# Local attention with sinks ahead of two feed-forward networks: queries in halves of 64, sinks in the second transpose, probabilities scaled on GpSimd

## What was changed

A block's queries are split in two halves of 64, which go to the two halves of TensorE's columns, so that a score matmul uses a quarter of the array. A half needs 196 keys: 128 in a first matmul and 68 (64 and the 4 sinks) in a second. So each head has 196 columns of probabilities for every block, the second transpose has 68 columns and brings the sinks with it, and the values come a second time in rows of 64 with the sinks' values beside them. GpSimd multiplies the probabilities with the inverse sums ahead of the transposes, in four instructions a group. The side transposes, their copies and the spreading of the inverse are gone. ScalarE copies the products out, two groups of steps lie between scores and transposes instead of one, and the ring of probabilities has 12 places instead of 6. VectorE builds the masks from two bands that GpSimd makes.

```diff
+def half_plan(n_blocks, sinks):
+
+    width = P + P // 2 + sinks
+    columns, key_at = list(range(sinks)), []
     for block in range(n_blocks):
...
+        key_at.append(len(columns))
+        columns += list(range(block * P, (block + 1) * P))
+        columns += list(range(sinks))
+    return width, key_at, columns
...
-    SEG, KEY_START, KEY_COLUMNS = paired_plan(NB, SINKS)
+    WIDTH, KEY_AT, KEY_COLUMNS = half_plan(NB, SINKS)
+    HALF = P // 2
...
-    T_LAG, D_LAG, S_LAG, V_LAG, X_LAG = 2, 2, 4, 4, 6
+    FIRST_KEYS = [(0 if i == 0 else KEY_AT[2 * i], KEY_AT[2 * i + 2] if i < 2 else KC) for i in range(3)]
+
+    D_LAG, T_LAG, V_LAG, X_LAG = 2, 4, 6, 6
...
+        def own_keys(b, h, i):
+            return raw[b][h * DH:(h + 1) * DH, KEY_AT[i]:KEY_AT[i] + P]
+
+        def tail_keys(b, h, i):
+            end = KEY_AT[max(i - 1, 0)] + P + SINKS
+            return raw[b][h * DH:(h + 1) * DH, end - TAIL:end]
+
+        def queries(b, h, i, half):
+            at = KC + i * P + half * HALF
+            return raw[b][h * DH:(h + 1) * DH, at:at + HALF]
 
...
+        def half_scores_at(k, h, half, lo, hi):
+            return psum[half * HALF:(half + 1) * HALF, 2 * h + k % 2, lo:hi]
...
+        def whole_T(k, h, half):
+            at = (k % 4 * 4 + 2 * h) * P + half * HALF
+            return probs_T[:, at:at + HALF]
+
+        def whole_T_of_both(k, h):
+            at, apart = (k % 4 * 4 + 2 * h) * P + HALF, 4 * P - HALF
+            return probs_T[:, at:at + 2 * apart].rearrange("p (k c) -> p k c", k=2)[:, :, 0:HALF]
+
+        def tail_T(k, h, half):
+            at = (k % 4 * 4 + 2 * h + 1) * P + half * HALF
+            return probs_T[0:TAIL, at:at + HALF]
...
+        def out_at(k, h, lo, hi):
+            return psum[h * DH:(h + 1) * DH, 6 + group_slot(k), lo * HALF:hi * HALF]
...
+                    sp.dma_start(half_values[b][:, :, :],
+                                 v_halves[b, bass.ds(it, 1), :, :].rearrange("a p n -> (a p) n")
+                                 .rearrange("p (n d) -> p n d", n=2 * NB)).then_inc(v_loaded[b], 16)
...
+            pool.memset(bands[:, :, :], 0.0).then_inc(setup, 1)
             pool.memset(identity[:, :], 0.0).then_inc(setup, 1)
-            pool.memset(masks[:, :, :], 0.0).then_inc(setup, 1)
...
-            def widen(it, k):
-                g = groups(it, k)
-                pool.wait_ge(inverted, g + 1)
-                if due(g - 1):
-                    pool.wait_ge(sides_ready, g - 1)
-                pool.sem_inc(widen_begun, 1)
-                pool.tensor_copy(inverse[:, group_slot(k), :, :].rearrange("p k (h d) -> p (k h) d", h=2),
-                                 denominator[:, group_slot(k), :, :].rearrange("p k h -> p (k h)").unsqueeze(2)
-                                 .to_broadcast([P, 4, DH])).then_inc(widened, 1)
+                               base=0, pattern=[[-1, P]], channel_multiplier=1).then_inc(setup, 1)
+            ordered += 1
+            pool.wait_ge(setup, ordered)
+            pool.nop().then_inc(bands_ready, 1)
+
+            def scale(it, k):
+                pool.wait_ge(inverted, groups(it, k) + 1)
+                pool.sem_inc(scale_begun, 1)
+                for j in range(2):
+                    for h in range(2):
+                        pool.tensor_scalar(probs_at(k + j, h), probs_at(k + j, h), denominator[:, group_slot(k), j, h:h + 1], None,
+                                           op0=ALU.mult).then_inc(scaled, 1)
...
+                act.activation(probs_T_at(k), transposed_at(k), ACT.Copy).then_inc(T_copied[0], 1)
+
+            def outs_to_x(it, k):
+                act.wait_ge(out_ready, groups(it, k) + 1)
+                flat = x_all[:, :, :].rearrange("p j t -> p (j t)")
+                at = (it + k // BODY) * TOKENS + PAIR(k) * SEQ + BLOCK(k) * P
+                act.activation(flat[:, at:at + 2 * P], outs_at(k), ACT.Copy).then_inc(x_copied, 1)
...
-            unrolled([once_a_group(S_LAG, sides_to_sbuf), once_a_group(0, first_exp), once_a_group(T_LAG, transposed_to_sbuf),
-                      once_a_group(0, last_exp), once_a_group(0, lambda it, k: first_exp(it, k + 1)),
-                      once_a_group(0, lambda it, k: last_exp(it, k + 1))], first_splits)
+            def exps_of_step(it, k):
+                for h in range(2):
+                    exps(it, k, h)
+
+            unrolled([once_a_group(0, exps_of_step), once_a_group(T_LAG, transposed_to_sbuf),
+                      once_a_group(0, lambda it, k: exps_of_step(it, k + 1)), once_a_group(X_LAG, outs_to_x)], first_splits)
+            transposed_to_sbuf(HEAD_PAIRS, -4)
             round_first_x(8, 9)
+            outs_to_x(HEAD_PAIRS, -6)
+            round_first_x(10, 11)
+            outs_to_x(HEAD_PAIRS, -4)
             transposed_to_sbuf(HEAD_PAIRS, -2)
-            round_first_x(10, 11)
-            sides_to_sbuf(HEAD_PAIRS, -2)
+            outs_to_x(HEAD_PAIRS, -2)
...
+            dve.memset(masks[:, :, :], 0.0).then_inc(masks_cleared, 1)
+
+            def masked_part(m, half, lo, hi):
+                dve.memset(masks[half * HALF:(half + 1) * HALF, m, lo:hi], MASKED).then_inc(masks_ready, 1)
+                return 1
+
+            def band_part(m, half, lo, band, first, n):
+                rows = slice(half * HALF, (half + 1) * HALF)
+                dve.tensor_copy(masks[rows, m, lo:lo + n], bands[rows, band, first:first + n]).then_inc(masks_ready, 1)
+                return 1
+
+            dve.wait_ge(masks_cleared, 1)
+            dve.wait_ge(bands_ready, 1)
+            made = 0
+            for m in range(MASKS):
+                if m:
+                    made += band_part(m, 0, 0, 1, 0, P)
+                    made += band_part(m, 1, P, 1, HALF, HALF)
+                else:
+                    made += masked_part(m, 0, 0, P)
+                    made += masked_part(m, 1, P, P + HALF)
+                made += band_part(m, 1, 0, 0, 0, P)
+                made += band_part(m, 0, P + SINKS, 0, 0, HALF)
+                if n_sink < SINKS:
+                    made += masked_part(m, 0, P + n_sink, P + SINKS)
+                    made += masked_part(m, 1, P + HALF + n_sink, WIDTH)
+            dve.wait_ge(masks_ready, made)
+            made += masked_part(0, 1, 0, n_sink)
+            made += masked_part(0, 0, P + SINKS, P + SINKS + n_sink)
+            if MASKS > 1:
+                made += masked_part(1, 0, 0, n_sink)
+            dve.wait_ge(masks_ready, made)
+
...
+                reused = steps(it, k) - PROBS_RING + 1
+                if due(reused):
+                    dve.wait_ge(transposed, reused)
                 dve.sem_inc(mask_begun, 1)
-                dve.tensor_tensor_reduce(out=probs[:, ring(k), 0:WIDTH[i], h], in0=scores_at(k, h, 0, WIDTH[i]),
-                                         in1=masks[:, MASK_OF[i], 0:WIDTH[i]], scale=-SCALE, scalar=3.0e38,
-                                         op0=ALU.add, op1=ALU.min, accum_out=neg_max[:, ring(k), h:h + 1]
-                                         ).then_inc(masked, 1)
+                dve.tensor_tensor_reduce(out=probs_at(k, h), in0=scores_at(k, h), in1=masks[:, min(i, MASKS - 1), :],
+                                         scale=-SCALE, scalar=3.0e38, op0=ALU.add, op1=ALU.min,
+                                         accum_out=neg_max[:, ring(k), h:h + 1]).then_inc(masked, 1)
...
-            def normalise(it, k):
-                dve.wait_ge(out_ready, groups(it, k) + 1)
-                token = PAIR(k) * SEQ + BLOCK(k) * P
-                flat = x_all[:, :, :].rearrange("p j t -> p (j t)")
-                at = (it + k // BODY) * TOKENS + token
-                dve.tensor_tensor(flat[:, bass.ds(at, 2 * P)], both_outs(), sides[:, group_slot(k), P:3 * P], ALU.mult
-                                  ).then_inc(x_copied, 1)
...
-            def sides_to_sbuf(it, k):
-                if group_slot(k):
-                    return
-                g = groups(it, k)
-                dve.wait_ge(sides_ready, g + 1)
-                if due(g - 1):
-                    dve.wait_ge(x_copied, g - 1)
-                at = 0 if CUT[BLOCK(k)] else P
-                dve.tensor_copy(sides[:, 0, at:3 * P], sides_at(at, 3 * P)).then_inc(sides_copied[0], 1)
...
-            unrolled([once_a_group(X_LAG, normalise), once_a_group(0, lambda it, k: mask(0, it, k)),
-                      once_a_group(0, lambda it, k: mask(1, it, k)), once_a_group(S_LAG, sides_to_sbuf),
-                      once_a_group(0, lambda it, k: mask(0, it, k + 1)), once_a_group(D_LAG, denominators),
-                      once_a_group(0, lambda it, k: mask(1, it, k + 1)), once_a_group(D_LAG, invert),
+            unrolled([once_a_group(0, lambda it, k: mask(0, it, k)), once_a_group(D_LAG, denominators),
+                      once_a_group(0, lambda it, k: mask(1, it, k)), once_a_group(D_LAG, invert),
```

(156 more changed lines are left out.)

107 lines of the change are left out of this document (31 added, 76 removed).

## The computation

```python
scores = scale * np.matmul(q, k.transpose(0, 1, 3, 2))
pos = np.arange(S)
is_sink = pos[None, :] < n_sink                     # n_sink = 4
rel = pos[:, None] - pos[None, :]
keep = is_sink | ((rel >= 0) & (rel < window))      # window = 128
scores = np.where(keep, scores, -1000000000.0)
a = np.exp(scores - np.max(scores, axis=-1, keepdims=True))
a = a / (np.sum(a, axis=-1, keepdims=True) + 1e-09)
attn_out = np.matmul(a, v)
x = attn_out.transpose(0, 2, 1, 3).reshape(B * S, H * D)
h = x @ w_in;  x = (h * np.clip(h + 3.0, 0.0, 6.0) / 6.0) @ w_out        # first network
h = x @ w_in2; y = (h * (1.0 / (1.0 + np.exp(-1.702 * h)))) @ w_out2     # second network
```

## Where the time went without the edit

| | |
|---|---|
| time, median of 3 runs | 605.78 us (605.13 to 606.45) |
| the profiled execution: time, span | 605.78 us, 604.0 us |
| TensorE matmul, weight load: busy in the span | 596.1 us (99%), 529.1 us (88%) |
| VectorE, ScalarE, GpSimd: busy in the span | 410.5 us, 273.4 us, 168.8 us |
| granted TensorE clock | 0.999 |
| first scores issued | 4.39 us |
| last scores of the attention loop issued | 86 us |

### Profiler output for the unedited kernel

One profiled execution on the slowest core, in us unless ns is written; L12 is line 12 of the kernel. 1 busy time (PEld: TensorE's weight loads), 2 busy tenths in 40 slices (PEclk: granted clock), 3 DMA queues, 4 the chain that ended last, 5 costly groups with the idle time before them and its releaser, 6 DMA issues.

```text
span 604.0 us, 11151 instructions
## 1 busy us (share of the span) xinstructions
PE 596.1 (99%) x4089; PEld 529.1 (88%) x4089; DVE 410.5 (68%) x813; ACT 273.4 (45%) x587; POOL 168.8 (28%) x180
## 2 busy tenths in 40 slices
PE   8999999999999999999999999999999999999997
PEld 6878779898898989999898989999898999989896
DVE  5778996779896464765556987899755457644543
ACT  6778774456454232532324745456423234322322
POOL 3245441879910000000000797894000000000000
PEclk9999999999999999999999999999999999999999
DMA  7633281587876354453634568778637445455501
GB/s 237 229 124 141 95 334 36 193 296 252 309 311 229 138 193 173 151 215 132 231 123 157 191 222 287 259 282 309 229 139 261 174 157 211 135 212 209 214 29 70
DMA packets 16568, 119.09 MB, mean 197 GB/s; under 512 B 1936, under 2 KB 2832, under 8 KB 10384
## 3 DMA queue, kind: packets, MB, share of 16 engines
q1 hardware_dynamic: 16096, 118.20, 54.2%
q10 hardware_dynamic: 432, 0.39, 0.2%
HBM read 86.08 MB, written 32.51 MB: 196 GB/s over the span
## 4 chain that ended last, share of the span: by engine, by line
PE 89%; DVE 5%; issue 3%; ACT 2%; POOL 1%; DVEq 0%; ACTq 0%
PE psum L1030 12%; PE psum L1032 12%; PE psum L1031 12%; PE psum L1073 7%; PE psum L1072 7%; PE psum L1074 7%; PE psum L1067 6%; PE psum L1068 6%; PE psum L1069 6%; PE psum L960 4%; PE psum L1000 3%; PE psum L971 3%; DVE gated L902 1%; PE psum L1005 1%; POOL up_split L542 1%
## 5 line engine op out<-in xcount | busy, mean ns | idle before, releaser
L1030 PE MATMUL psum<-x_split,up_split 128*128 128x256 f32 x672 | 190.9, 284 | 0.5 <-POOL up_split L542 0.4
L1032 PE MATMUL psum<-x_split,up_split 128*128 128x256 f32 x672 | 190.1, 283 | 0.0
L1031 PE MATMUL psum<-x_split,up_split 128*128 128x256 f32 x672 | 190.1, 283 | 0.0
L1030 PEld LDWEIGHTS psum<-x_split,up_split 128*128 128x128 f32 x672 | 128.8, 192 | 4.9 <-POOL up_split L542 2.8
L1031 PEld LDWEIGHTS psum<-x_split,up_split 128*128 128x128 f32 x672 | 128.8, 192 | 1.6
L1032 PEld LDWEIGHTS psum<-x_split,up_split 128*128 128x128 f32 x672 | 128.8, 192 | 0.0
L542 POOL TENSOR_TENSOR up_split<-up_raw,up_split 128x512 fp32r<-128x512 f32 (+1 forms) x32 | 38.6, 1225 | 190.3 <-ACT up_split L633 190.3
L884 DVE TENSOR_TENSOR hidden<-psum,hidden 128x512 f32<-128x512 f32 x48 | 33.0, 687 | 77.5 <-PE psum L1032 77.5
L695 ACT ACTIVATE gated<-hidden,one_half 128x512 f32<-128x512 f32 x48 | 32.5, 719 | 100.2 <-DVE hidden L895 100.2
L1067 PE MATMUL psum<-gated_split,down_split 128*128 128x512 f32 x192 | 75.0, 391 | 0.0
L1068 PE MATMUL psum<-gated_split,down_split 128*128 128x512 f32 x192 | 75.0, 391 | 0.0
(11 more groups left out here) (80 smaller groups left out, 902.9 us busy)
## 6 DMA issues: line engine op xcount, KB each, us to landing
up_split<-kept_up SPq DMA_DIRECT2D x32, 1792.0 KB, 7.4
kept_up<-up_split SPq DMA_DIRECT2D x16, 1792.0 KB, 6.6
up_raw<-w SPq DMA_DIRECT2D x16, 512.0 KB, 8.6
down_raw<-w SPq DMA_DIRECT2D x16, 512.0 KB, 9.4
raw<-qk SPq DMA_DIRECT2D x7, 900.0 KB, 4.6
values<-v_keys SPq DMA_DIRECT2D x8, 384.0 KB
out<-y_stage SPq DMA_DIRECT2D x12, 256.0 KB, 8.6
raw<-qk SPq DMA_DIRECT2D x2, 194.0 KB, 4.1
```

What stands on the lines that cost most here:

```text
L1030: pe.matmul(product_at(q), w_high, x_high, start=d == 0, stop=False)
L1031: pe.matmul(product_at(q), w_high, x_low, start=False, stop=False)
L1032: last = pe.matmul(product_at(q), w_low, x_high, start=False, stop=d == 1)
```

## Timing with the edit

Change in run time: +3.9%.

| | before | after |
|---|---|---|
| time, median | 605.45 us (605.05 to 606.45) | 629.59 us (627.48 to 630.36) |
| ratio, with 95% interval | | 1.0391 (1.0362 to 1.0419) |
| span of the profiled execution | 604.0 us | 627.8 us |
| TensorE matmul busy | 596.1 us (99%) | 592.1 us (94%) |
| GpSimd busy | 168.8 us | 227.3 us |

The kernel became 24.1 us slower. The last row of the table comes from the chains of waits: the feed-forward part begins 23.8 us later, so the loss lies in the attention stage.

The account below looks back on a forecast made before the run. TensorE was taken to bound the attention stage: a mean group falls from 3.6 to about 3.2 us, 24 times 0.4 is 10 us, less about 2 us for the ends, given as 605.8 - 8.5, about 597 us (585 to 614).

Parts of the forecast that it names:

- the price of a multiplication on GpSimd: Attention stage, GpSimd: four scalings of 196 columns a group estimated at 1.3 us, from a copy of 256 columns in 0.40 us.
- The others then fit: Attention stage: VectorE and ScalarE lose work, GpSimd gains 1.3 us for 0.4 us removed; all fit TensorE's 3.2 us a group.
- TensorE's part: Attention stage: 2.7 us a group by columns; at about 0.037 us a matmul record, 3.2 us with the transposes.
- The strongest way to slower: TensorE's matmuls: a 0.055 us floor makes 60 records 3.3 us, a group 4.2 us, total about 620 us; slower had 0.27.
- The sum: Whole kernel: 24 groups times 0.4 is 10 us gained, less about 2 us; written as 605.8 - 8.5, about 597 us.
- Two microseconds for the ends: Attention stage's ends: about 2 us lost to VectorE's mask building before the first mask and a pipeline one group longer.

## Afterwards

### Why the prediction was wrong

**The main cause.** I forecast 597 us and the kernel took 629.59. The new scaling of the probabilities on GpSimd takes 0.75 us for 196 columns, 3.0 us a group of two steps, and with up to 1.3 us of weight work GpSimd needs 4.2 to 4.3 us a group where TensorE had needed 3.6 before. With the layout padded to 80 rows, the third weight pair's sums behind the last scaling and the down weights loaded late, the kernel took 620.70 us with the scaling and 593.36 us without it: 27.3 us. So the 24.1 us of loss are 27.3 us for the scaling and 8.9 us for those three other things, less the 11.9 us that the halves are worth; the 0.2 us over lie within the spread of the kernel before.

**The step that failed is the price of a multiplication on GpSimd.** I took it from a copy, 256 columns in 0.40 us, and estimated 1.3 us for four of 196 columns. As a price for copies that was right: a copy of the 196 columns in place took 0.352 us. The multiplication by a constant took 0.698 us and by a column 0.770 us (medians; four in a row by a column take 3.0 us). The rate that I had from a copy belongs to that operation, and the same trace held a warning: GpSimd's two-input sums of 256 columns took 0.73 to 0.96 us in the kernel before. The Trainium skill, GPSIMD Engine Reference, "4.1 Engine selection", says that one-input work on GpSimd runs at roughly line rate. The copies fit a steady rate (casts of 512 and of 1,024 columns took 0.61 and 1.03 us, 0.8 ns a column); the multiplication by a constant, also one input, took twice the copy's time, and the measurement decides.

**"The others then fit" followed from it.** Even with that price, I had added GpSimd's scaling to its weight work without saying the sum: 1.3 + 1.3 = 2.6 us, under the 3.2 us that I gave TensorE but not far. An engine at half load (7.52 us of 15) that receives a per-group job deserves its own line in the sum. With the measured price that line reads 3.0 + 1.3 = 4.3 us and is the largest of all.

**TensorE's part was right in kind and a little too careful.** I said that a group would need 2.7 us by its columns (0.88 for the scores, 0.88 for the value products, 0.95 for the transposes), if the four quarters of the array work at once, and estimated 3.2 us because the matmul records (the entries that the profile makes for matmuls) nearly double. With the scaling left out TensorE worked without a break and a group took 2.81 to 2.93 us. The 32 score records took 0.83 us, 0.026 us a record, which is what the columns say, so the quarters do work at once. The 28 value records took 1.07 us, 0.038 us a record, 0.2 us more than their columns say, and the transposes 1.02 us. The strongest way to slower that I named, a floor of 0.055 us a record with about 620 us, was therefore the wrong one. The kernel did get slower, but in another way, and that 620 us lies near measured times is coincidence. The sum had a slip besides: 10 us less 2 us is 8 us, and I took off 8.5.

**Two microseconds for the ends was too little.** Masks cost nothing: VectorE finished them at 5.1 us, before the first scores were complete. But the load of the third weight pair stood behind the last values' loads, which were issued at 89.4 us (73.9 us in the kernel before), and GpSimd waited 4.9 us for it ahead of its last scalings; TensorE stood still for 6.2 us and came back at a granted clock of 0.50. How much of that delay is the longer pipeline and how much the slower pace was not measured apart. With those sums moved behind the last scaling the kernel took 620.08 us instead of 629.59: 9.5 us for the wait and the clock behind it.

**Where the rest of the gain went.** With the scaling left out and the waits mended, halves gave 593.36 us against 605.24 us, 11.9 us. With the scaling on VectorE, 80 rows and each piece of GpSimd's weight work started only when a group had been scaled, the kernel took 602.10 us, and 601.71 us with the down weights loaded late as well. So the scaling costs 8.4 us there instead of 27.3, and the change is worth 3 to 4 us; VectorE is then the limit, busy for 29.98 of the 30 us from 50 to 80 us. The columns promise 0.9 us a group, 21.6 us in all. Of these about 4 us are lost because TensorE's group takes 2.88 us on average and not 2.7 (an estimate, 24 times 0.18 us), about 2 us in a stop near 17 us whose cause is open, and some to ScalarE, which comes close to TensorE (27.59 us of 30); the rest was not traced.

### What to carry to other kernels

Price an operation from a row of the same operation on the same engine; a copy's rate did not carry over to a multiplication on GpSimd, where it was off by a factor of two. When a change gives an engine work in every group, write down that engine's new sum beside that of the busiest one, since its share of busy time before hides how near it comes. And look at what stands in order in front of the new work: here a job that waited 4.9 us for a load, ahead of work that TensorE needed, cost 9.5 us.

### What the runs showed of the hardware

- GpSimd's work holds up VectorE's scaling, which reads and writes SBUF: 0.25 us for one on average with GpSimd idle (four in 1.01 us), 1.0 us with it busy (four in 4.00 us). GpSimd itself hardly suffered there (its sums of 256 columns took 0.72 to 0.87 us). With the scaling on VectorE, starting GpSimd's piece of weight work right after it brought the time from 609.32 to 602.10 us. VectorE's masks, read from PSUM, did not suffer (347 ns on average in that stretch, 355 ns later). The Trainium skill, SBUF — State Buffer, "Who interferes with whom", describes an exclusive lock on a port pair that the two engines share, held for a whole instruction; these rows agree.
- A transfer of 68 rows of 6 KB ran at 103 GB/s with 28.6% of the DMA engines' time. The Trainium skill, DMA: Bandwidth & Descriptors, "Why a DMA increments its semaphore by 16 and not by 1", says that the number of engines is the largest divisor up to 16 of the slowest dimension, which is 4 for 68; the share, between four and five of 16, roughly agrees. Padding to 80 rows took the kernel after from 629.59 to 625.06 us.
- Thirty-two float32 score records on quarters of the array ran in 0.83 us, a record every 0.026 us; the 28 value records, of 64 and 128 columns, needed 0.038 us each.
